# Windowed attention in a fused three-stage kernel: order of VectorE's work, place of one addition, order of the run-in

### What does this kernel compute?

```python
scores = scale * np.matmul(q, k.transpose(0, 1, 3, 2))     # (2, 8, 768, 768), head size 64
keep = is_sink | in_window                                 # 4 sinks, window 128
scores = np.where(keep, scores, -1000000000.0)
scores = scores - np.max(scores, axis=-1, keepdims=True)
a = np.exp(scores)
a = a / (np.sum(a, axis=-1, keepdims=True) + 1e-09)
return np.matmul(a, v).astype(np.float32)
...
ye = a @ v @ wo[e]           # experts; the kernel multiplies wo and w_in beforehand
...
h = x @ w_in                 # gated layer
```

### What does the change do?

Three parts. In the steady loop VectorE does `copy_group(i)` after both tiles of group i+2 have been masked, where it did it between the two. `add_eps` goes from VectorE to GpSimd, behind `gather_sinks` of the same pair. In the run-in VectorE, ScalarE and TensorE take the parts of the fused blocks in another order.

```diff
+            def add_eps(p):                      # in GpSimd's block
+                pool.wait_ge(s_["expd"], 2 * T * (p + 1))
+                if p:
+                    pool.wait_ge(s_["sums_inverted"], p)
+                nc.gpsimd.tensor_scalar(RIa[:, :, :], RSa[:, p % 2, :, :], 1.0, EPS_SUM, ALU.mult, ALU.add).then_inc(s_["eps_added"], 1)
...
             gather_sinks(0)
+            add_eps(0)
...
                 if p + 1 < PAIRS:
                     gather_sinks(p + 1)
+                    add_eps(p + 1)
                 scale_x(p)
...
+            fused_high(0)                        # ScalarE's run-in
             exp_group(3)
             copy_group(2)
-            fused_high(0)
+            fused_high(1)
             exp_group(4)
-            fused_high(1)
+            fused_high(2)
             exp_group(5)
-            fused_high(2)
             fused_high(3)
...
-            def add_eps(p):                      # in VectorE's block
-                dve.wait_ge(s_["expd"], 2 * T * (p + 1))
-                nc.vector.tensor_scalar(RIa[:, :, :], RSa[:, p % 2, :, :], EPS_SUM, None, ALU.add).then_inc(s_["dve_step"], 1)
             def invert_sums(p):
-                dve.wait_ge(s_["dve_step"], p + 1)
+                dve.wait_ge(s_["eps_added"], p + 1)
...
             mask_group(2)                        # VectorE's run-in
+            low_of_w_o()
             copy_group(0)
-            low_of_w_o()
-            copy_group(1)
             low_of_w_in(0)
             mask_group(3)
+            fused_low(0)
+            copy_group(1)
+            low_of_w_in(1)
+            mask_group(4)
+            fused_low(1)
             copy_group(2)
-            add_eps(0)
-            mask_group(4)
-            low_of_w_in(1)
             invert_sums(0)
-            fused_low(0)
-            fused_low(1)
             mask_group(5)
...
                 last = g == GROUPS - 1           # VectorE's steady loop
-                if last:
-                    add_eps(p)
...
                 if i + 2 < STEPS:
                     mask_tile(i + 2, 0)
-                copy_group(i)
                 if i + 2 < STEPS:
                     select_tile(i + 2, 1)
                     mask_tile(i + 2, 1)
+                copy_group(i)
                 if last:
                     copy_sinks(p)
...
             fuse(1)                              # TensorE's run-in
+            fuse(2)
             score_group(5)
-            fuse(2)
             fuse(3)
```

More of the change, by code:

```diff
@@ L252, in fused_attention_experts_gated @@
             "sinks_gathered", "sinks_turned", "sinks_in", "weighed", "x_taken", "x_scaled", "x_high", "x_low", "x_copied", "x1_high",
-            "dve_step", "wb_split", "wo_split", "dve_chain",
+            "eps_added", "wb_split", "wo_split", "dve_chain",
             "projected", "keys_high", "keys_in", "queries_high", "queries_in", "values_in", "e_scored", "e_masked", "e_expd",
```

### Where does the old version spend its time?

How to read it: one execution, slowest core, us unless ns; L and a number is a source line. 1 busy time by engine, 2 the same in 40 slices (tenths; PEclk the granted TensorE clock), 3 DMA queues, 4 the chain that set the end, 5 groups by cost and what they waited for, 6 DMA issues and landing times.

```text
span 359.8 us, 7102 instructions
## 1 busy us (share of the span) xinstructions
PE 346.1 (96%) x2640; PEld 288.9 (80%) x2640; DVE 190.9 (53%) x595; ACT 162.8 (45%) x464; POOL 119.8 (33%) x134
## 2 busy tenths in 40 slices
PE   7979799989999999999999999999999999999997
PEld 3647566655579889888999878899998889999886
DVE  1686367787743466674618575895569200255100
ACT  2644467767651555674546566461125213111111
POOL 5392078774571604521001077874004000000000
PEclk9989999999999999999999999999999999999999
DMA  8650155656423100000000024321000120000021
GB/s 285 239 188 2 48 188 190 209 172 210 144 69 105 40 21 1 2 3 2 0 2 2 0 64 116 106 56 29 0 2 0 58 89 30 2 1 0 31 81 65
DMA packets 13809, 25.64 MB, mean 71 GB/s; under 512 B 1648, under 2 KB 6096, under 8 KB 13776
## 3 DMA queue, kind: packets, MB, share of 16 engines
q1 hardware_dynamic: 13776, 25.20, 21.8%
HBM read 22.00 MB, written 3.19 MB: 70 GB/s over the span
## 4 chain that ended last, share of the span: by engine, by line
PE 84%; DVE 9%; ACT 4%; issue 2%; DVEq 0%; ACTq 0%
PE banks L1517 14%; PE banks L1286 13%; PE banks L1287 12%; PE banks L1288 12%; PE banks L1443 6%; PE banks L1415 6%; PE banks L1398 5%; PE banks L1355 5%; PE banks L1306 4%; ACT Pa L567 2%; DVE PTm L893 2%; PE banks L1364 2%; DVE w_inL L939 2%; PE banks L1468 2%; DVE banks L863 2%
## 5 line engine op out<-in xcount | busy, mean ns | idle before, releaser
L567 ACT ACTIVATE Pa<-Pa,NMa 128x132 f32<-128x132 f32 x96 | 37.7, 395 | 25.5 <-DVE NMa L879 25.5
L656 ACT ACTIVATE Pb<-Pb,NM 128x128 f32<-128x128 f32 (+5 forms) x48 | 31.7, 661 | 19.0 <-DVE NM L1032 19.0
L1143 DVE SCALAR_TENSOR_TENSOR G<-banks,g_col,b_row 128x384 f32<-128x384 f32 x16 | 9.9, 618 | 51.1 <-PE banks L1517 50.5
L1306 PE MATMUL banks<-kd,qd 64*128 64x260 f32 (+1 forms) x192 | 33.2, 438 | 3.0 <-DVE NMa L879 2.3
L1032 DVE CUSTOM_DVE_ANT_0 Pb<-banks,causal 128x128 f32<-128x128 f32 (+5 forms) x48 | 27.7, 621 | 14.9 <-PE banks L1398 14.8
L1517 PE MATMUL banks<-w_sgL,vnH 128*128 128x384 f32 x96 | 32.4, 338 | 0.0
L705 ACT ACTIVATE gH<-G 128x384 fp32r<-128x384 f32 x16 | 8.4, 526 | 43.0 <-DVE G L1146 43.0
L879 DVE CUSTOM_DVE_ANT_0 Pa<-banks,win 128x132 f32<-128x132 f32 x96 | 23.8, 290 | 6.7 <-PE banks L1306 5.9
L1306 PEld LDWEIGHTS banks<-kd,qd 64*128 64x128 f32 x192 | 16.0, 202 | 13.6 <-DVE NMa L879 7.4
L893 DVE TENSOR_TENSOR PTm<-banks,before 128x512 f32<-128x512 f32 (+1 forms) x24 | 14.4, 602 | 18.1 <-ACT PTa L576 17.2
L509 POOL TENSOR_TENSOR yS<-RI,gate_w 128x768 f32<-128x768 f32 x4 | 5.9, 1476 | 53.3 <-DVE RI L1055 53.3
(11 more groups left out here) (177 smaller groups left out, 941.0 us busy)
## 6 DMA issues: line engine op xcount, KB each, us to landing
kd<-in_kT SPq DMA_DIRECT2D x8, 396.0 KB, 4.6
qd<-in_qT SPq DMA_DIRECT2D x8, 384.0 KB, 5.9
va<-in_v SPq DMA_DIRECT2D x8, 384.0 KB, 3.7
R<-inverses SPq DMA_DIRECT2D x16, 192.0 KB, 3.4
out<-O SPq DMA_DIRECT2D x11, 256.0 KB, 2.0
raw<-in_w_sgT SPq DMA_DIRECT2D x9, 256.0 KB, 2.7
w_in_raw<-in_w_in SPq DMA_DIRECT2D x2, 1024.0 KB, 9.8
raw<-in_w_b SPq DMA_DIRECT2D x8, 193.0 KB, 3.7
```

What stands on the lines that cost most here:

```text
L567: nc.scalar.activation(Pa[s][:, h, t, 0:BLK], Pa[s][:, h, t, 0:BLK], ACT.Exp, bias=NMa[:, s, h, t:t + 1], scale=-1.0, accum_out=RSa[:, s, ...
L656: nc.scalar.activation(Pb[e][t][:, :], Pb[e][t][:, :], ACT.Exp, bias=NM[:, e, t:t + 1], scale=-1.0, accum_out=RS[:, 2 * duo + e, t:t + 1]) ...
L1306: last = nc.tensor.matmul(banks[:, 2 * u + h, 0:w], qd[s][half, t * P:(t + 1) * P], kd[s][half, c:c + w], start=True, stop=True)
```

### How fast was the old version?

| | before |
|---|---|
| time, median of 2 runs | 361.35 us (361.25 to 361.45) |
| the profiled execution's own time | 361.61 us |
| its span | 359.8 us |
| TensorE (PE) busy, whole span | 346.1 us, 96% |
| VectorE (DVE) busy, whole span | 190.9 us, 53% |
| ScalarE (ACT) busy, whole span | 162.8 us, 45% |
| GpSimd (POOL) busy, whole span | 119.8 us, 33% |
| 18 to 38 us: PE, DVE, ACT, POOL busy | 16.62, 14.79, 8.70, 10.34 us |
| 38 to 74 us: PE, DVE, ACT, POOL busy | 33.83, 22.29, 24.04, 22.81 us |
| 74 to 104 us: PE, DVE, ACT, POOL busy | 27.40, 22.24, 20.92, 19.04 us |

### Faster or slower?

The kernel now needs 2.5% less time.

The changed kernel takes 351.08 us (median of 9 runs, 350.18 to 352.19), the kernel before, run on the same chip, 360.09 us (median of 8, 359.53 to 361.45). The ratio is 0.975, 95% interval 0.973 to 0.977: 9.0 us faster. Forecast were 3.8 us, and 351.08 us lies outside the range of 355.2 to 360.6 us.

A forecast was written before the change was run, and what follows sets the result against it. The prediction took TensorE to bound the kernel, so only its idle time could be won. Terms 2.4 + 0.8 + 1.2 = 4.4 us, taken as 3.8 us for possible overlap, gave 357.6 us, range 355.2 to 360.6 us.

The forecast's parts named there:

- TensorE bounds the kernel; only its idle time can be won.: Attention stage, 38 to 104 us: TensorE busy 61.2 of 66 us; only 4.8 us idle there and some 3 us in run-in winnable.
- The sums' constant: Ends of pairs: addition on GpSimd ahead of its product avoids the stall; 0.9, 0.5, 0.5 and 0.5 us, together 2.4 us.
- The last pair's 0.5 us: Sums' constant, last pair: 0.5 us gain counted beside three late pairs, within the 2.4 us.
- The triangle behind the masks: Steady loop, once a pair: second tile spared 1.03 us wait for ScalarE and 0.69 us triangle; little reaches the end, 0.8 us.
- The two steady terms: Steady loop: the sums' constant moved to GpSimd, 2.4 us, and the triangle moved behind the masks, 0.8 us.
- The run-in: Run-in: weights' low part starts about 0.69 us earlier, third fused block no longer waits 0.55 us for a bank; 1.2 us.
- The discount for overlap: Whole sum: 4.4 us taken as 3.8 us, since parts may overlap or come back as waits elsewhere.
- The way to the other side, late triangles and sums: Weighing waits some 0.2 us in about 20 groups, GpSimd's sums late: some 364 us; slower by over 2% chance 0.03.

### Why the prediction missed

The main cause of the 9.0 us is the run-in, whose new order brought some 5 to 6 us of it; 1.2 us were forecast there. What is shown: with the run-in's order changed alone, the kernel took 355.13 us against 359.45 us, and the 24 small matmuls at the end of the first pair (its sinks) came at 37.05 us in place of 41.97 us (both traces have slow matmuls near 8 us). Between two traces without them they came at 39.79 us with the old order and at 34.27 us in the changed kernel. A large part is one call, VectorE's low part of the first fused block, which frees the PSUM bank of the third: done ahead of the next masks and subtractions, it made the kernel before 3.8 us faster (ratio 0.990, 0.986 to 0.993), and put back late in the changed kernel it cost 2.4 us. The rest belongs to the other moves of the run-in, which were not tried one by one. In the old order TensorE runs dry for two to three microseconds during the fused blocks (0.49 us of work in the window from 20 to 22 us). In most executions its granted clock then falls: in the profiled one to 0.54 to 0.60 for some 4 us, so that the second block took 4.6 us in place of 2.9 us.

Point by point:

- **"TensorE bounds the kernel; only its idle time can be won."** True where the clock is full: the 244.9 us behind attention did not move. It left out that busy time shrinks too. TensorE was busy 346.1 us before and 339.5 us after with the same matmuls. Some 1.7 us of that is the fall of the granted clock (4.6 us in place of 2.9 us for the second block), which stood in the profile: the page's clock row had an 8 in its third slice. Some 2.9 us more are slow matmuls between 7.9 and 14 us (eight for the scores took 2.10 us in place of 1.15 us), which are not the change's.
- **The sums' constant, 2.4 us forecast.** The mechanism is right. The 12-element operation on VectorE began inside a GpSimd product and ended with it. Moved alone it shortened the steady part (from the first to the eighth pair's sinks) by 1.98 us, and each pair from the third to the seventh took 9.58 us, where three had taken 10.1 to 10.5 us. The last pair's 0.5 us were not there: its addition took 0.16 us before and met no product.
- **The triangle behind the masks, 0.8 us forecast.** With the constant moved as well, the pairs shrank from 9.58 to 9.31 us, which makes 1.2 us (69.77 against 70.96 us from the first to the eighth pair's sinks). Alone it took 2.85 us off, since it also moved the additions ahead of the products. The two steady terms were forecast at 3.2 us together and measured 3.17 us.
- **The run-in, 1.2 us forecast.** This is the step that failed, by some 4 us. It counted the 0.69 us of a triangle and the 0.55 us of one wait, both read from one trace, and took all else as it stood. It didn't ask what the waits of TensorE for the subtractions (1.19 and 1.18 us) were doing to the work behind them, and didn't see that VectorE's four subtractions were slow themselves: 4.64 us before, 2.48 us after. They ran beside GpSimd's two subtractions from 18.6 to 21.7 us. In the changed kernel they start 3.5 us earlier, most of it because its start had no slow matmuls, and GpSimd's begin when they end. That meeting depends on the moment: in another trace with the old order they started at 14.58 us and took 2.49 us, and TensorE waited 2.90 us at the third block instead. Neither wait was there with the new order, at a slow start or at a fast one.
- **The discount for overlap, 0.6 us.** The parts do overlap (alone they took 11.5 us off, together 9.0 us), but the two steady terms came out whole without a discount. The constant's move also protects the rest: with the run-in's order alone the steady part became 1.0 us longer, as three additions took 1.28 to 1.66 us. A run-in that ends earlier shifts additions and products against each other, and with the constant on GpSimd ahead of the product none of these stalls was left.
- **The way to the other side, late triangles and sums.** It did not come: VectorE waited for GpSimd's sum once, 0.4 us, and TensorE was not seen waiting for a triangle.

The traces of the two kernels differ by 3.17 us in the steady part and by 7.70 us in the run-in, 10.9 us and not 9.0 us. The slow matmuls at the start of the kernel before's trace appear or fail to appear with other orders too and cost 2.7 to 2.9 us there. Between traces with the same kind of start the run-in's order is worth 4.9 us (37.05 against 41.97 us, both slow) and 5.5 us (34.27 against 39.79 us, neither slow), which with 3.17 us makes 8.1 to 8.7 us in all; the 0.3 to 0.9 us that are left to the medians' 9.0 us stay open.

The section "Who interferes with whom" of "SBUF — State Buffer" in the Trainium skill states that VectorE and GpSimd share one pair of ports, that a VectorE operation in a two-port mode and one of GpSimd exclude each other for a whole instruction, and that a VectorE operation with two SBUF inputs contends with a GpSimd operation that reads SBUF. The traces agree: the addition from 85.05 to 86.08 us ended with the product that ran from 84.23 to 86.05 us, and in the kernel before two of VectorE's subtractions of SBUF tensors took 1.76 and 1.75 us beside GpSimd's, where the one that started ahead of them took 0.68 us. Which mode the addition ran in, no row shows.

That TensorE's clock is gated by how busy the engine has been is stated in "TensorE: Matmul & The Clock Gate" in the Trainium skill, section "What's actually happening". The windows agree: 0.54 to 0.60 granted behind the thin stretch of the kernel before, 0.50 to 0.74 behind the empty one of the kernel with the triangle moved alone, and 1.00 throughout the changed kernel's run-in. But with the low part of the first fused block put back late, the clock stayed at 1.00 behind a window with 0.22 us of work.

### What carries over to other kernels?

When two or more products share a pair of PSUM banks, put the operation that frees a bank ahead of anything that isn't needed sooner; one such call was worth 2.4 to 3.8 us here. A hole in TensorE's work can cost more than its idle time: look at the granted clock in the windows behind it, in more than one execution. A tiny VectorE operation on SBUF that falls beside a long GpSimd operation can cost 1 to 1.7 us in place of 0.17 us; here it paid to give it to GpSimd ahead of the long one, above all before other changes shift the two against each other.

### What did the runs show that was not expected?

- The clock fell behind a stretch without a long gap: in the kernel before the idle times were 1.19 and 1.18 us with one matmul in between. In the changed kernel with the first block's low part put back late, whose trace has a gap of 2.23 us, the mean clock stayed at 0.999 or 1.0 in three executions of four. What decides it stays open. Of the 23 counted executions of the kernel before that ran beside the experiments, one kept a mean clock of 1.0, and it took 357.02 us, some 2.5 us less than the others' middle.
- The first scores' matmuls ran at about half rate in three of eight traces (2.10 us in two of them and 1.68 us in the third, in place of 1.15 us for eight), in kernels that are the same up to there. The window from 8 to 10 us of the kernel before shows a granted clock of 1.00 all the same, so that column doesn't show every slow stretch, and one trace per kernel can be off by 2 to 3 us. Why it happens stays open. One execution of the changed kernel took 354.34 us at a mean clock of 1.0; it and one of 350.86 us are not among the nine, and with them the median is 351.08 us as well.
- Effects do not add up: the run-in's order, the triangle's move and the constant's move alone took 4.3, 3.3 and 3.9 us off (medians), 11.5 us together, and the whole change 9.0 us. The triangle's and the constant's move both mend the same stalls, and the constant's move alone sometimes mended the run-in's hole as well.
